# Masked attention before two feed-forward networks: unmatched rows found through a floor column in PSUM, and outputs kept on their partitions

## The edit

The four score banks get a 385th column that holds -2^39 throughout. The row maximum reads it along, so that a row without a match has a maximum of exactly -2^39, its exponentials and its sum are zero, and GpSimd makes the even share from the maximum alone. The flag no longer enters the divisor: ScalarE adds the epsilon to the sums in place, and VectorE takes the reciprocal. The projection puts its bits on PSUM partitions 64 to 107, where the mask rows stand in SBUF, with a broadcast operand in place of a per-partition scalar. For odd heads the high and low halves of v change places, so that the output is made on the partitions where it is stored. The declarations of semaphores are left out here (`epsilon_added` and `unmatched_found` are new, `weights_done` and `even_done` go).

```diff
...
             at(i + 1.14, "exponentiate", i)
             at(i + (4.1, 3.66, 4.24)[i % HQ], "normalise", i)
         for i in range(0, STEPS, HQ):
-            at(i + 3.42, "invert", i)
-            at(i + 4.04, "weigh", i)
+            at(i + 3.2, "find_unmatched", i)
+            at(i + 3.3, "add_epsilon", i)
+            at(i + 3.62, "invert", i)
         for i in range(0, STEPS, 2):
             for n in range(3):
                 u = i // 2 * 3 + n
...
         attn_lowpart = sb("attn_lowpart", [P, HALF])
         attn_raw = sb("attn_raw", [P, S])
         proj_raw = sb("proj_raw", [P, BITS])
-        proj_ops = sb("proj_ops", [P, 4, PC], F32R)
+        proj_ops = sb("proj_ops", [P, 2, D + PC + MASK_ROWS], F32R)
         row_negmax = sb("row_negmax", [P, STEPS])
         row_sum = sb("row_sum", [P, STEPS])
-        row_inverse = sb("row_inverse", [P, STEPS])
         row_weight = sb("row_weight", [P, STEPS])
         row_even = sb("row_even", [P, STEPS])
         kq_scale = sb("kq_scale", [P, 1])
...
         def attend_of(u):
 
             return (TURN * u + TURN - 1) // (HQ * KT)
+
+        def head_rows(h):
+
+            return slice(D * (h % 2), D * (h % 2) + D)
 
         def x_slice(j):
             tile_pair, half = j // 4, j % 2
...
                 if stage == "project":
                     h, half = key
                     if (h, half) == (0, 0):
-                        e.wait_ge(setup_done, 8)
+                        e.wait_ge(setup_done, 9)
                     if h == 0:
                         e.wait_ge(first_k_bottom, half + 1)
                         e.wait_ge(first_k_low, half + 1)
...
                         e.wait_ge(low_moved[h % 2], moved(h))
                     turn_bank_free(e, (stage, key))
                     ps = turn_psum((stage, key))
-                    for n, ops in enumerate((q_ops, q_ops, k_ops, k_ops)):
-                        made = e.matmul(ps[0:PC, 0:HALF], proj_ops[:, n, :], ops[:, h % OPS, columns(half)], start=n == 0, stop=n == 3)
+
+                    for n, (ops, part) in enumerate(((q_ops, 0), (q_ops, 1), (k_ops, 0), (k_ops, 1))):
+                        first = 0 if n < 2 else PC - SIDE
+                        made = e.matmul(ps[0:D + PC, 0:HALF], proj_ops[:, part, first:first + D + PC], ops[:, h % OPS, columns(half)],
+                                        start=n == 0, stop=n == 3)
                     made.then_inc(projected, 1)
                 elif stage == "score":
                     h, qt = divmod(key[0], KT)
...
 
 
         def vector_program(e):
-            def invert_rows(i):
-                rows = slice(i, i + HQ)
-                e.wait_ge(exp_done, i + HQ)
-                e.tensor_scalar(row_inverse[:, rows], row_sum[:, rows], 1e-9, None, ALU.add).then_inc(sums_inverted, 1)
-                e.wait_ge(sums_inverted, 2 * (i // HQ) + 1)
-                e.reciprocal(row_inverse[:, rows], row_inverse[:, rows]).then_inc(sums_inverted, 1)
-
+
+            e.memset(psum[:, 0:2 * SCORE_SLOTS, HALF:HALF + 1], -BIG / 2).then_inc(setup_done, 1)
             e.memset(proj_ops[:].bitcast(F32), 0.0).then_inc(setup_done, 1)
             e.memset(half_col[:], 0.5).then_inc(setup_done, 1)
             e.memset(kq_scale[TOP, :], SCALE).then_inc(setup_done, 1)
...
                         op0=ALU.mult, op1=ALU.subtract).then_inc(first_k_low, 1)
                     if half == 0:
                         e.wait_ge(proj_loaded, 32)
-                        e.wait_ge(setup_done, 1)
+                        e.wait_ge(setup_done, 2)
                         for side in range(2):
-                            at = slice(SIDE * side, SIDE * side + MASK_ROWS)
-                            hi, lo = (proj_ops[:, 2 * side + n, at].rearrange("p (c b) -> p c b", c=2) for n in range(2))
+                            at = slice(D + PC * side, D + PC * side + MASK_ROWS)
+                            hi, lo = (proj_ops[:, part, at].rearrange("p (c b) -> p c b", c=2) for part in range(2))
                             raw = proj_raw[:].unsqueeze(1).to_broadcast([P, 2, BITS])
                             e.tensor_copy(hi, raw).then_inc(setup_done, 1)
-                            e.wait_ge(setup_done, 5 + 2 * side)
+                            e.wait_ge(setup_done, 6 + 2 * side)
                             e.tensor_tensor(lo, raw, hi.bitcast(F32), ALU.subtract).then_inc(setup_done, 1)
                         e.wait_ge(first_q_high, 1)
                         e.tensor_tensor(q_ops[BOTTOM, 0, cols], raw_q[BOTTOM], q_ops[BOTTOM, 0, cols].bitcast(F32),
...
                         e.tensor_tensor(p_normal[:, n, :], p_raw[:, :, n], p_inverse[:], ALU.mult).then_inc(p_normal_done, 1)
                 elif stage == "scale_k" and key[0] == 1:
                     e.wait_ge(kq_loaded, 32)
-                    e.wait_ge(setup_done, 4)
+                    e.wait_ge(setup_done, 5)
                     e.tensor_scalar(kq_raw[:], kq_raw[:], kq_scale[:], 1.0, ALU.mult, ALU.mult).then_inc(early_scaled, 1)
                 elif stage == "low_qk" and key[0] == 1:
                     cols = columns(key[1])
...
                         e.wait_ge(flips_loaded, 16)
                     if scores_before(h) and half == 0:
                         e.wait_ge(scored, scores_before(h))
-                    e.tensor_scalar(qm_ops[D:D + PC, h % OPS, columns(half)], turn_psum(("project", key))[0:PC, 0:HALF],
-                                    0.0, flips[0:PC, :], ALU.is_gt, ALU.not_equal).then_inc(mask_bits_done, 1)
+                    e.scalar_tensor_tensor(out=qm_ops[D:D + PC, h % OPS, columns(half)], in0=turn_psum(("project", key))[D:D + PC, 0:HALF],
+                                           scalar=0.0, in1=flips[D:D + PC, :].to_broadcast([PC, HALF]), op0=ALU.is_gt,
+                                           op1=ALU.not_equal).then_inc(mask_bits_done, 1)
                 elif stage == "mask_rows" and key[0] < 2:
                     h = key[0]
                     e.wait_ge(mask_bits_done, 2 * h + 2)
...
                     i = key[0]
                     e.wait_ge(scored, i + 1)
                     bank = score_bank(i)
-                    e.tensor_reduce(row_negmax[:, i:i + 1], psum[:, bank:bank + 2, 0:HALF], AXES.XY, ALU.max,
+                    e.tensor_reduce(row_negmax[:, i:i + 1], psum[:, bank:bank + 2, 0:HALF + 1], AXES.XY, ALU.max,
                                     negate=True).then_inc(negmax_done, 1)
                 elif stage == "invert":
-                    invert_rows(key[0])
-                elif stage == "weigh":
                     i = key[0]
-                    rows = slice(i, i + HQ)
-                    e.wait_ge(sums_inverted, 2 * (i // HQ) + 2)
-                    e.scalar_tensor_tensor(out=row_weight[:, rows], in0=row_negmax[:, rows], scalar=BIG / 2, in1=row_inverse[:, rows],
-                                           op0=ALU.is_lt, op1=ALU.mult).then_inc(weights_done, 1)
+                    e.wait_ge(epsilon_added, i // HQ + 1)
+                    e.reciprocal(row_weight[:, i:i + HQ], row_sum[:, i:i + HQ]).then_inc(sums_inverted, 1)
                 elif stage == "low_turned":
                     u = key[0]
                     e.wait_ge(turned_high, u + 1)
...
                 elif stage == "assemble":
                     j = key[0]
                     h, half = divmod(j, 2)
-                    rows = slice(D * (h % 2), D * (h % 2) + D)
+                    rows = head_rows(h)
                     e.wait_ge(lowpart_copied, j + 1)
                     if j >= 4 and h % 2 == 0:
                         e.wait_ge(x_low_done, x_count(j - 2))
-                    e.tensor_tensor(attn_raw[rows, columns(half)], psum[0:D, OUT_BANK, 0:HALF], attn_lowpart[0:D, :],
+                    e.tensor_tensor(attn_raw[rows, columns(half)], psum[rows, OUT_BANK, 0:HALF], attn_lowpart[rows, :],
                                     ALU.add).then_inc(assembled, 1)
                 elif stage == "early_split":
                     k = key[0]
...
                     bank = score_bank(i)
                     e.activation(probs[:, i % PROBS, :].rearrange("p (a b) -> p a b", a=2), psum[:, bank:bank + 2, 0:HALF], ACT.Exp,
                                  bias=row_negmax[:, i:i + 1], accum_out=row_sum[:, i:i + 1]).then_inc(exp_done, 1)
+                elif stage == "add_epsilon":
+                    i = key[0]
+                    e.wait_ge(exp_done, i + HQ)
+                    e.activation(row_sum[:, i:i + HQ], row_sum[:, i:i + HQ], ACT.Copy, bias=1e-9).then_inc(epsilon_added, 1)
                 elif stage == "high_turned":
                     u = key[0]
                     e.wait_ge(turned, u + 1)
...
                     e.wait_ge(attended, PARTS * (j + 1))
                     if j > 0:
                         e.wait_ge(assembled, j)
-                    e.activation(attn_lowpart[0:D, :], psum[D:P, OUT_BANK, 0:HALF], ACT.Copy).then_inc(lowpart_copied, 1)
```

(26 more changed lines are left out.)

## What the kernel has to compute

```python
# q, k, v: (2, 8, 768, 64) float32; proj: (64, 6)
q_bits = (einsum("bhsd,dk->bhsk", q, proj) > 0)
k_bits = (einsum("bhsd,dk->bhsk", k, proj) > 0)
powers = 2 ** arange(6)
mask = sum(q_bits * powers)[:, :, :, None] == sum(k_bits * powers)[:, :, None, :]
scores = where(mask, q @ k.T / sqrt(64), -1e9)
scores = scores - max(scores, axis=-1)
attn = exp(scores)
attn = attn / (sum(attn, axis=-1) + 1e-9)       # a row with no match: 1/768 each
x = heads_joined(attn @ v)                       # (1536, 512)
# then a mixture of 4 experts (512 -> 1024 -> 512, relu, weighted by domain_probs)
# and a feed-forward network (512 -> 2048 -> 512)
```

## Where the time went without the edit

| | |
|---|---|
| median of 3 runs | 1050.59 us (1049.95 to 1050.86) |
| the profiled execution | 1051.43 us, span 1049.3 us |
| busy: PE / VectorE / ScalarE / GpSimd | 1022.1 / 493.7 / 392.0 / 463.1 us |
| granted TensorE clock | 1.0 throughout |
| row maxima (L650) | 96, 947 ns each |
| low parts of the transposed probabilities (L663) | 144, 681 ns each |
| exponentials (L787) | 96, 899 ns each |
| transposes (L499) | 576, 273 ns each |

### One profiled run, no edit

How to read it: one execution, slowest core, us unless ns; L and a number is a source line. 1 busy time by engine, 2 the same in 40 slices (tenths; PEclk the granted TensorE clock), 3 DMA queues, 4 the chain that set the end, 5 groups by cost and what they waited for, 6 DMA issues and landing times.

```text
span 1049.3 us, 12997 instructions
## 1 busy us (share of the span) xinstructions
PE 1022.1 (97%) x4976; PEld 861.7 (82%) x4976; DVE 493.7 (47%) x789; ACT 392.0 (37%) x726; POOL 463.1 (44%) x437
## 2 busy tenths in 40 slices
PE   5899999999999999999999999999999999999998
PEld 3788888888988888888888888888888888888887
DVE  6899999997322222222222222222375334253342
ACT  4788888886311302113021120211225225052240
POOL 2788888875010262442624426243115427053250
PEclk9999999999999999999999999999999999999999
DMA  5744344520510110111101111011110201101002
GB/s 139 209 122 128 100 128 122 129 60 9 201 40 1 41 41 1 41 41 41 41 1 41 40 41 41 1 41 41 41 41 1 81 1 40 41 1 41 1 21 101
DMA packets 28269, 59.94 MB, mean 57 GB/s; under 512 B 3888, under 2 KB 6576, under 8 KB 28080
## 3 DMA queue, kind: packets, MB, share of 16 engines
q1 hardware_dynamic: 27888, 58.72, 18.9%
q10 hardware_dynamic: 320, 0.39, 0.1%
HBM read 38.24 MB, written 3.17 MB: 39 GB/s over the span
## 4 chain that ended last, share of the span: by engine, by line
PE 77%; DVE 19%; issue 1%; ACT 1%; SPq 0%; DMA 0%; ACTq 0%
PE psum L443 75%; DVE row_negmax L650 7%; DVE probsT_lo L663 7%; DVE qm_ops L639 2%; DVE attn_raw L672 1%; DVE row_inverse L582 1%; PE psum L512 1%; DVE row_weight L658 1%; PE psum L499 1%; PE psum L485 1%; ACT probs L787 0%; PE psum L487 0%; DVE row_inverse L584 0%; DMA kq_raw<-in_qT 0%; SPq L380 0%
## 5 line engine op out<-in xcount | busy, mean ns | idle before, releaser
L443 PE MATMUL psum<-x_hi,w_hi 128*128 128x512 f32 (+1 forms) x592 | 227.0, 384 | 0.0
L443 PE MATMUL psum<-x_lo,w_hi 128*128 128x512 f32 (+1 forms) x592 | 226.9, 383 | 0.0
L443 PE MATMUL psum<-x_hi,w_lo 128*128 128x512 f32 (+1 forms) x592 | 226.9, 383 | 0.0
L846 POOL TENSOR_TENSOR w_lo<-w_raw,w_hi 128x512 fp32r<-128x512 f32 x96 | 123.3, 1291 | 221.7 <-ACT w_hi L755 221.7
L826 ACT ACTIVATE h_hi<-psum 128x512 fp32r<-128x512 f32 (+1 forms) x92 | 54.2, 589 | 390.6 <-PE psum L443 390.6
L688 DVE SCALAR_TENSOR_TENSOR h_lo<-psum,h_hi 128x512 fp32r<-128x512 f32 (+1 forms) x92 | 62.6, 680 | 187.5 <-ACT h_hi L826 187.5
L443 PE MATMUL psum<-h_hi,w_hi 128*128 128x512 f32 x384 | 149.4, 389 | 0.0
L443 PE MATMUL psum<-h_lo,w_hi 128*128 128x512 f32 x384 | 149.4, 389 | 0.0
L443 PE MATMUL psum<-h_hi,w_lo 128*128 128x512 f32 x384 | 149.4, 389 | 0.0
L909 POOL TENSOR_TENSOR acc<-acc,tmp 128x512 f32<-128x512 f32 x72 | 93.2, 1295 | 119.1 <-DVE tmp L708 119.1
L443 PEld LDWEIGHTS psum<-x_hi,w_lo 128*128 128x128 f32 x592 | 111.2, 188 | 21.9
(11 more groups left out here) (75 smaller groups left out, 1481.9 us busy)
## 6 DMA issues: line engine op xcount, KB each, us to landing
w_raw<-in_w SPq DMA_DIRECT2D x16, 1024.0 KB, 5.2
w_raw<-in_w_in SPq DMA_DIRECT2D x4, 1024.0 KB, 5.0
w_raw<-in_w_out SPq DMA_DIRECT2D x4, 1024.0 KB, 5.1
v_raw<-in_v SPq DMA_DIRECT2D x16, 192.0 KB, 2.5
gate<-gate_dram SPq DMA_DIRECT2D x1, 3072.0 KB, 9.6
out<-acc SPq DMA_DIRECT2D x12, 256.0 KB, 2.0
kq_raw<-in_kT SPq DMA_DIRECT2D x15, 192.0 KB, 3.1
kq_raw<-in_qT SPq DMA_DIRECT2D x15, 192.0 KB, 3.4
```

The source lines that it names most:

```text
L443: made = e.matmul(psum[:, bank, 0:width], left, right, start=t == 0 and n == 0, stop=t == MT - 1 and n == 2)
L846: e.tensor_tensor(w_lo[:, u % 2, t, :], w_raw[:, u % 2, t, :], w_hi[:, u % 2, t, :].bitcast(F32), ALU.subtract).then_inc(w_low_done, 1)
```

## Measured

Faster: a run takes 0.53% less time than it did.

| | before | after |
|---|---|---|
| median (7 runs each) | 1050.97 us (1049.95 to 1053.22) | 1045.42 us (1042.61 to 1047.65) |
| ratio, 95% interval | | 0.9947 (0.9937 to 0.9957) |
| the profiled execution | 1051.43 us, span 1049.3 | 1042.86 us, span 1040.7 |
| busy: PE / VectorE / ScalarE / GpSimd | 1022.1 / 493.7 / 392.0 / 463.1 us | 1018.7 / 473.0 / 394.3 / 462.5 us |

The account below looks back on a forecast made before the run. The prediction took VectorE to bound the attention from about 20 to 250 us, with TensorE and ScalarE close behind: half heads fall by 0.32 us to about 7.15 us, times 32 is 10 us, giving 1041 us (1034 to 1048).

Parts of the forecast that it names:

- the whole 0.8 us: Attention, per half head: VectorE's work falls from 7.34 to about 6.5 us, but TensorE and ScalarE stand close behind.
- the 25.4 us: Attention, VectorE: 32 epsilon additions (16.1 us) and 32 flag multiplications (9.3 us) removed, all of it on the chain of waits.
- the 0.15 above: Attention: half head forecast at about 7.15 us, though ScalarE was estimated to need 7.0 us and TensorE 6.9 us.
- 0.32 us times 32: Attention: each of 32 half heads becomes 0.32 us shorter, 10 us in all.
- the 10 forecast: Whole kernel: 10 us gained in the attention, with everything behind it moving forward by that.
- the strongest way to the other side: Attention, ScalarE: waiting for its own sums costs 0.7 us instead of 0.2; half head 7.55 us, kernel 1053 us.

## Looking back

### Why the prediction was right

The prediction was 1041 us (1034 to 1048), faster with 0.87. Measured were 1045.42 us and, in a second measurement, 1043.19 us, against 1050.97 and 1050.67 us: faster, within the range, and by 5.5 and 7.5 us instead of 10.

**Main cause.** The attention was paced by VectorE, and the change takes two instructions of three elements per half head from it, the epsilon addition (503 ns) and the multiplication by the match flag (292 ns). With this part of the change alone (floor column, epsilon on ScalarE, no flag in the divisor; mask bits and outputs as before) the kernel took 1043.15 us against 1050.54 us (ratio 0.9931), and the chain of waits from 150 to 165 us, which had been VectorE's, was TensorE's in the changed kernel. This part also lets GpSimd make its even share earlier, which was not run by itself; but GpSimd has no piece in that chain of the kernel before. The other way round, with the addition put back on VectorE that engine was busy 97.1 of 100 us again and had most of the chain.

**How much a half head gains.** The forecast was that not the whole 0.8 us would be gained, because TensorE with 6.9 us and ScalarE with 7.0 us per half head stand close behind VectorE's 7.47, and that a half head would fall to 7.15 us, by 0.32 us. The row maxima in the traces, one for each of the three steps of a half head, give 7.49 us before and 7.18 us after, 0.31 us less (7.12 us in the second trace). TensorE was busy 118.4 of 120 us afterwards. This step was right, and it is the one that carries the forecast: counting the 25.4 us that the two instructions had cost would have been wrong by far. That 7.15 was met so closely is in part luck: neither 6.9 nor 7.0 gives it, the 0.15 above was put on without a reason, and the terms were off in both directions. At 7.18 us per half head the busy times of 120 to 240 us make 7.1 us for TensorE, which became the limit, 6.7 for ScalarE instead of 7.0, and 6.7 for VectorE instead of 6.5.

**The term that was mis-sized: 0.32 us times 32.** The saving was put on all 32 half heads. In the trace it holds for steps 24 to 84 (20 half heads, 6.3 us); the first 8 half heads give 1.7 us instead of 2.6, and the last 4 give 0.6 instead of 1.3. In the first 8 (20 to 76 us) VectorE had over 72% of the chain of waits before the change, but there TensorE did not take over from it: 18.5% of the chain was then GpSimd's normalising, 6.8% the wait for the next head's q, and 25.0% time in which an engine waited for nothing that the profile shows. Why the change wins only 0.2 us per half head there is open. A lag behind the kernel before (1.6 us at step 13, with GpSimd waiting 3.0 us for q while two weight loads of 1 MB fill the DMA engines, and a stretch at half clock) is gone by step 16; with the row sums' part of the change alone the trace has no such lag and the full clock, and its lead at step 24 is 1.8 us all the same.

That makes the 8.6 us of the profiled executions. The median's 5.5 us (7.5 us in the second measurement) is less still: the executions of the changed kernel scatter over 6 us, and the profiled ones are not among the longest, so no trace shows what they lose. With the two loads cut into eight pieces and spread over the attention the changed kernel took 1040.19 us and the kernel before 1049.28 us, 9.1 us apart and close to the 10 forecast. The loads are not thereby shown to be the reason: in the profiled executions this edit gives 1.7 us before the change and 2.3 us after it, and the lead at step 24 stays at 1.7 us.

**ScalarE.** Forecast were 0.2 us of work and 0.2 us of waiting for its own sums; measured were 206 ns and 1.0 us of idle time in all 32 additions. So the strongest way to the other side, 0.7 us of waiting and 1053 us, did not come about. With the addition put back on VectorE (loads spread in both, on two chips) the kernel took 1043.53 us instead of 1040.19: by the medians moving it is worth 3.3 us, by the profiled executions 1.1 us. The rest is the flag's removal and an addition that takes 319 ns instead of 503 where it stays; how it divides between them was not measured.

**Mask bits and partitions.** 0 to 2 us were counted for the new form of the mask bits. They fell from 610 to 561 ns, 1.6 us in all, and this part alone gave nothing that can be measured (1050.88 against 1050.54 us, ratio 1.0004, 0.9995 to 1.0012).

### What to carry to other kernels

When an engine is the limit of a stage, work out per round what the next engines need before counting what is taken from it: 0.8 us less on VectorE gave 0.31 us, because TensorE needed 7.1 of the 7.49 us (6.9 by the estimate). Then ask for every part of the stage what takes over there: where TensorE did, the change gave 0.31 us per half head, and in the first 8 half heads, where GpSimd and the wait for q have a large part of the chain, 0.2 us. A median that lies 2.6 us from the profiled execution is not explained by that execution's trace. A tiny instruction with a long mean is worth a look at what runs beside it when it ends.

### What the runs showed of the hardware

VectorE's additions to three columns (SBUF to SBUF, one tensor and constants) waited for GpSimd: in the kernel before 25 of 32 took 0.60 us on average and ended within 0.04 us of a GpSimd instruction that was under way, against 0.16 to 0.17 us for the 7 others. Two of these began 0.06 us behind the start of a GpSimd instruction and did not wait. The product of maximum flag and inverse, with two SBUF inputs, showed the same (12 of 32, 0.52 us, otherwise 0.14 to 0.17 us). The reciprocal did not: 23 of 32 were run beside a GpSimd instruction, and took 0.18 us like the rest. The Trainium skill, "SBUF — State Buffer", section "Who interferes with whom", says that VectorE and GpSimd share a pair of SBUF ports that one instruction holds to its end, and names `tensor_scalar` (where it enters a 2-port mode) and instructions with two SBUF inputs (against a GpSimd instruction that reads SBUF) among those that contend for it; these traces agree.

TensorE's granted clock fell in the changed kernel from 1.00 to 0.50 (1.2 GHz) at 38 to 40 us, after TensorE had been busy 1.77 of the 4 us from 32 to 36; it was 1.00 again from 42 us. In the profiled execution of the kernel before it had been busy 2.31 of the same 4 us, and the clock stayed at 1.00. The busy time of that stretch does not sort the traces: with the weight loads spread TensorE was busy 2.81 of these 4 us and the clock was 0.81 in them; with the row sums' part alone it was busy 2.40 us and the clock stayed at 1.00.
